# Requesting a row tile before the store of the previous result, in the first mixture of a fused attention and mixture-of-experts kernel

## The diff under test

In the first mixture (s == 0), SP requests tile t+2 instead of t+1 in pass t of its loop, ahead of its wait for the result of tile t-1. The request for tile `ahead + 1` goes in front of the loop, ahead of the store of tile `ahead - 2`. The table of rows gets one more tile of rows, since one tile more is now requested than is used; SP waits for that tile at the end. The second mixture keeps its order.

```diff
-    rows = [nc.dram_tensor(f"rows_by_slot_{s}", [TILES * P, w], F32, kind="Internal").ap()
+    rows = [nc.dram_tensor(f"rows_by_slot_{s}", [(TILES + 1) * P, w], F32, kind="Internal").ap()
...
-                blank(rows[0], TILES * DM, 4 * DM, r - 1)
+                blank(rows[0][0:TILES * P], TILES * DM, 4 * DM, r - 1)
...
                 load_tile(ahead)
                 if s == 0:
+                    sp.wait_ge(z.tile_turned, ahead + 1)
+                    load_tile(ahead + 1)
                     store_tile(ahead - 2)
                 with sp.Fori(ahead, tiles) as t:
-                    load_tile(t + 1)
                     if s == 0:
+                        load_tile(t + 2)
                         store_tile(t - 1)
+                    else:
+                        load_tile(t + 1)
                 if s == 0:
                     store_tile(tiles - 1)
+                    sp.wait_ge(z.x_landed, 16 * tiles + 32)
+                    sp.sem_inc(passed, 1)
                     sp.wait_ge(z.y_stored, 16 * tiles + 16)
                     sp.sem_inc(z.all_stored, 1)
```

More of the change, by code:

```diff
@@ L618, in _ @@
                     load_v(2 * r + j - 1, 1 - j)
-                blank(rows[0], TILES * DM, 4 * DM, r - 1)
+                blank(rows[0][0:TILES * P], TILES * DM, 4 * DM, r - 1)
             load_v(HEADS - 1, 1)
             for target, width, size, start in (
-                    (rows[0], TILES * DM, 4 * DM, HEADS // 2 - 1), (rows[1][0:SPARE * P], SPARE * WIDE, 4 * WIDE, 0),
+                    (rows[0][0:TILES * P], TILES * DM, 4 * DM, HEADS // 2 - 1), (rows[1][0:SPARE * P], SPARE * WIDE, 4 * WIDE, 0),
                     (hidden_out[NT * P:], (TILES - NT) * DM, 4 * DM, 0),
```

## What the kernel has to compute

```python
for e in range(E):                      # E = 8 experts; x is 1536 x 512, F = 1024
    for k in range(2):
        mask = top2[:, k] == e
        h = np.maximum(x[mask] @ w1[e], 0.0)
        out[mask] += top2_w[mask, k, None] * (h @ w2[e])
```

## Where the time went without the edit

| what | value |
|---|---|
| median of 3 executions | 944.85 us (943.21 to 945.9) |
| span of the profiled execution | 937.8 us |
| TensorE matmul (PE) busy | 845.2 us, 90% |
| GpSimd (POOL) busy | 568.9 us, 61% |
| VectorE (DVE) busy | 535.7 us, 57% |
| ScalarE (ACT) busy | 374.5 us, 40% |
| chain that ended last, PE | 75% |
| chain that ended last, DMA | 4% |
| row tile requests (line 665) | 37, 256 KB each, median 3.3 us from issue to landing |

### Profiler output for the unedited kernel

How to read it: one execution, slowest core, us unless ns; L and a number is a source line. 1 busy time by engine, 2 the same in 40 slices (tenths; PEclk the granted TensorE clock), 3 DMA queues, 4 the chain that set the end, 5 groups by cost and what they waited for, 6 DMA issues and landing times.

```text
span 937.8 us, 16758 instructions
## 1 busy us (share of the span) xinstructions
PE 845.2 (90%) x4655; PEld 707.8 (75%) x4656; DVE 535.7 (57%) x978; ACT 374.5 (40%) x630; POOL 568.9 (61%) x383
## 2 busy tenths in 40 slices
PE   4899999999993699999999999999946699999994
PEld 4688888888882588788887787888734488888883
DVE  5888888888875444454454455445326444455541
ACT  2878878887773311411111111111444023443110
POOL 7675665757603888944444444444880787998474
PEclk9999999999997799999999999999977699999998
DMA  7634445263796566744434333434672665676422
GB/s 164 175 106 107 114 121 144 59 162 104 319 386 225 187 239 245 239 151 160 134 117 140 124 134 134 135 129 143 198 259 100 147 212 193 229 237 207 132 95 108
DMA packets 78210, 157.36 MB, mean 168 GB/s; under 512 B 27876, under 2 KB 28644, under 8 KB 75494
## 3 DMA queue, kind: packets, MB, share of 16 engines
q1 hardware_dynamic: 44742, 67.86, 23.6%
q10 hardware_dynamic: 26624, 67.12, 21.5%
q0 software_dynamic: 6816, 22.04, 7.0%
HBM read 107.66 MB, written 49.33 MB: 167 GB/s over the span
## 4 chain that ended last, share of the span: by engine, by line
PE 75%; POOL 6%; DVE 5%; issue 5%; DMA 4%; ACT 3%; SPq 1%; ACTq 0%; DVEq 0%; POOLq 0%
PE banks L1478 15%; PE banks L1480 15%; PE banks L1479 15%; PE banks L1310 5%; PE banks L1328 4%; PE banks L1329 3%; PE banks L1493 3%; PE banks L1301 3%; PE banks L1302 3%; POOL arena L801 3%; PE banks L1278 3%; DMA tokens_and_shared<-rows_by_slot 2%; PE banks L1467 2%; PE banks L1340 2%; POOL tokens_and_shared L332 2%
## 5 line engine op out<-in xcount | busy, mean ns | idle before, releaser
L801 POOL TENSOR_TENSOR arena<-raw_ring,arena 128x1024 fp32r<-128x1024 f32 x128 | 303.2, 2402 | 191.7 <-ACT arena L996 190.9
L996 ACT ACTIVATE arena<-raw_ring 128x1024 fp32r<-128x1024 f32 x128 | 133.8, 1058 | 416.6 <-PE banks L1480 212.2
L1478 PE MATMUL banks<-arena,split_x 128*128 x352 | 143.0, 406 | 5.3 <-DVE split_x L516 4.4
L1478 PE MATMUL banks<-arena,split_h 128*128 x352 | 142.1, 404 | 6.2 <-DVE split_h L549 3.3
L1480 PE MATMUL banks<-arena,split_x 128*128 x352 | 139.8, 397 | 0.0
L1479 PE MATMUL banks<-arena,split_x 128*128 x352 | 139.6, 396 | 0.0
L1480 PE MATMUL banks<-arena,split_h 128*128 x352 | 137.8, 392 | 0.0
L1479 PE MATMUL banks<-arena,split_h 128*128 x352 | 137.6, 391 | 0.0
L522 DVE TENSOR_SCALAR tokens_and_shared<-banks 128x512 f32<-128x512 f32 x88 | 60.7, 690 | 108.3 <-PE banks L1480 92.8
L1150 DVE TENSOR_TENSOR arena<-banks,arena 128x384 fp32r<-128x384 f32 x192 | 99.1, 543 | 20.4 <-ACT arena L924 20.4
L1144 DVE TENSOR_REDUCE top<-banks 128x1 f32<-128x768 f32 x96 | 91.1, 949 | 19.8 <-PE banks L1302 18.9
(11 more groups left out here) (206 smaller groups left out, 1397.2 us busy)
## 6 DMA issues: line engine op xcount, KB each, us to landing
raw_ring<-in_moe_w ACTq DMA_DIRECT2D x128, 512.0 KB
tokens_and_shared<-rows_by_slot SPq DMA_DIRECT2D x37, 256.0 KB, 3.3
rows_by_slot<-arena SPq DMA_DIRECT2D x8, 1024.0 KB
raw_ring<-in_q SPq DMA_DIRECT2D x40, 192.0 KB, 3.6
raw_ring<-in_k SPq DMA_DIRECT2D x40, 192.0 KB, 4.0
results_by_slot<-tokens_and_shared SPq DMA_DIRECT2D x29, 256.0 KB
rows_by_slot<-arena SPq DMA_DIRECT2D x5, 1028.0 KB
results_by_slot<-arena SPq DMA_DIRECT2D x5, 1024.0 KB
```

The source lines that it names most:

```text
L801: gp.tensor_tensor(arena[:, lo:lo + PIECE], ring[:, slot * PIECE:(slot + 1) * PIECE], arena[:, hi:hi + PIECE].bitcast(F32), ALU.subtract). ...
L996: act.activation(arena[:, hi:hi + PIECE], ring[:, slot * PIECE:(slot + 1) * PIECE], ACT.Copy).then_inc(w_high, 1)
L1478: pe.matmul(out_ap, left[:, 0, tile], hi, start=(b == 0), stop=False)
```

## Forecast, written ahead of the run

The prediction took TensorE to bound the first mixture, at 12.26 us per undisturbed tile, with late row tiles breaking the rhythm. Costly waits of 4.07 + 3 x 1.46 = 8.5 us off 944.85 gave 936.3 us, between 932.5 and 942.0.

## Timing with the edit

The edit saved 1.2% of the run time.

The changed kernel took 932.15 us (929.84 to 932.58, 4 runs) beside 944.03 us (941.62 to 945.9, 4 runs) for the kernel before, measured beside it: a ratio of 0.9878, 95% interval 0.9855 to 0.9902, or 11.9 us less. The profiled spans are closer than that: 930.3 against 937.8 us, 7.5 less.

The account below looks back on a forecast made before the run.

Parts of the forecast that it names:

- sat on the result of the tile before: First mixture, SP's order: buffer free at 570.92, request out at 578.28; the change sends it 7 us earlier, covering even 6.28 us.
- The feared collision with the weights: First mixture: earlier transfers and their 256 KB delay weight pieces, TensorE waits for those; about 949 us; slower by over 0.3%: 0.03.
- The price of a late tile: First mixture, TensorE: a late tile costs more than its wait, as matmuls restart slowly; 4.07 us first, 1.46 us later.
- The sum: First mixture, six waits for row tiles: four taken as costly, 4.07 + 3 x 1.46 = 8.5 us.
- two waits as nearly free: First mixture: of the transpose's six waits for its row tile, the two not counted in the 8.5 us.
- That what follows moves forward as a whole: Second mixture: its gathers on GpSimd start when TensorE's results are stored, so everything after should move forward as a whole.
- 944.85 - 8.5: Whole kernel: the 8.5 us of costly waits taken off 944.85 us, giving 936.3 us.

## Looking back

### Why the prediction was right in its mechanism and short in its size

**The main cause.** In the kernel before, TensorE, which sets the pace of the first mixture, waited for row tiles that landed late, and every such wait cost more than its length: the step around an idle time of 0.49 us took 1.44 us too much, that around 1.43 us took 3.89. The change sends each request as soon as the buffer is free, and TensorE no longer waits there. In the profiled executions the stretch from the first transpose of hidden values to the result that releases the next mixture's gathers fell from 318.96 to 309.10 us. Of the 9.86 us, 9.79 are seven steps that had been longer than the undisturbed 12.27 us; five of them, 9.51 us, held a wait for a row tile. With the longer table, the unused tile and the final wait alone, and the old order, the kernel took 938.41 us beside 936.64 for the kernel before (ratio 1.0012, 0.9994 to 1.0029), so nothing else of the change matters.

**That the request left late because SyncE (SP), which issues the requests and the stores, sat on the result of the tile before: right.** Before, a request left 7.4 us after the transpose had freed the buffer and had 4.46 us to land. Now it leaves 0.18 us after and has 11.65 us. When the request was instead held until 0.58 us later than before, but placed ahead of the store, the kernel took 941.78 us, 5 us more than the kernel before beside it. The same run answers the question whether the store in front in the same queue is to blame: it was behind the request there, and the tiles were late all the same. Whether the store lengthens a transfer isn't shown: two late ones took 4.5 us each where 4.9 and 5.25 had been seen, but the longest took 6.63 where 6.28 had been seen.

**What makes a transfer long: not named in the prediction, and shown in the main.** With the weight pieces of six experts cut from 512 to 64 KB, and the old order, the steps stayed at 12.27 us until full pieces, those of the second mixture, were under way again; then three steps were too long. The transfer that had taken 6.28 us took 3.1. Tiles and weights are issued by different engines, yet the weights slow the tiles. Not every tile that meets full pieces is late: in one trace of the old order seven of eleven landed in 3.4 to 3.6 us beside them, and what singles out the late ones is open. The Trainium skill, in "DMA: Bandwidth & Descriptors", section "Issuing engines are not separate DMA queues", says that transfers started by ScalarE, SyncE and GpSimd run on the same 16 engines and interleave; the trace agrees, with the weights at 63.7% of the engines' time and SP's transfers at 24.8% while the tile took 6.28 us.

**The feared collision with the weights: it costs the first mixture nothing.** The rival was that earlier requests would delay weight pieces until TensorE waited for those. In the first mixture of the changed kernel no step behind the first was longer than 12.27 us. Row tiles still took up to 5.6 us to land there (5.8 in its second trace), but there is room for 11.65.

**The price of a late tile: about right.** The sum took 4.07 us for the first late tile and three times 1.46 us for later ones, 8.5 us in all, and two waits as nearly free. Step by step these were 3.89, 1.65, 1.79 and 1.44 us, together 8.77: the term for the later tiles was taken from the cheapest of them. Of the two waits taken as free, one (0.23 us long) came with a step 0.74 us too long, so it wasn't free. The other, 1.26 us long in the last tile, cost TensorE 1.79 us, more than the sum's usual price. It came out free only because it lay behind the result that releases the gathers, where GpSimd set the pace; the prediction hadn't seen that, and was lucky. Two steps without a wait add 0.28, and that gives 9.79 against 8.5 us.

**That what follows moves forward as a whole: nearly.** The result that releases the gathers was stored 8.84 us earlier and the first product of the next router began 8.56 us earlier. Then 1.3 us was lost at one tile of the second mixture. Its row tile was late, since the request was held until the rows had been scattered, and GpSimd's split of a weight piece ended 0.2 us later still.

**The step that was mis-sized** is the last one, "944.85 - 8.5": a loss read from one profiled execution was taken off the median of others. The profiled execution had a span of 937.8 us. A launch adds some 1.9 us (932.25 us for a span of 930.3), so it was an execution of about 939.7 us, below all four timed ones of the kernel before (941.62 to 945.9). Between the two profiled executions the change was worth 7.5 us, near the 8.5 of the sum; between the medians it was worth 11.9 and, in a later measurement, 12.4 us. The kernel before also differs from one measurement to the next, with medians of 944.03, 936.64 and 940.55 us, the last two on two different chips; on which chip its trace was taken isn't known. The two traces of the old order had 8.4 and 9.8 us of excess. What the slower executions lost beyond that lies in no trace. It may be further late tiles, or a fall of the clock behind more of them, since the edge is narrow (below); that is argued and not shown. So 8.5 us was forecast where 11.9 us was gained, and the measured 932.15 us lies 0.35 us below the stated range of 932.5 to 942.0. Part of that is the start of the sum: with a fourth execution the median before was 944.03 and not 944.85 us. Applied to 944.85, the measured ratio of 0.9878 gives 933.3, just inside the range.

**How the gain divides** is known only roughly. With the loop early and the one request in front of it late, the kernel took 932.99 us, where the changed kernel took 928.12 and the kernel before 940.55. By these medians the loop brought 7.6 and the first request 4.9 us, but the trace gives the tile behind that request 1.9 us. In the traces the rest of the difference, 2.1 of 4.0 us, lies behind the first mixture.

### What to carry to other kernels

When one sequencer issues both loads and stores, look at what it waits for between them: a load behind a wait for a result starts when the result is there, not when its buffer is free. Compare the time that a load has with its longest landing, not with its median; here 4.46 us against a median of 3.3 looked covered, and against 4.9 to 6.3 us it wasn't. Before a sum is made from one profile, set its span beside the timed runs: this one, launch included, lay some 4 us below the median, and the loss read from it was smaller than the gain between the medians. And ask of every wait whether the chain that ended last passes through it: one of the six here did not.

### What was unexpected in the hardware

A short wait can cost the clock. At the first late tile of the kernel before, TensorE was idle for 1.43 us, made four transposes, and was idle for 0.46 us more:

```profile
392.72 0.66 PE L1467 MATMUL banks<-ident,tokens_and_shared 128*128 128x128 f32 x4 [1.43 <-DMA tokens_and_shared<-rows_by_slot]
393.84 0.79 PE L1478 MATMUL banks<-arena,split_h 128*128 x1 [0.46 <-issue]
```

Its granted clock fell with that (stretch, its length, busy time of each engine with instructions, PEclk, DMA share, GB/s):

```profile
386.00:393.00 7.00, 5.57 (x27) 4.29 (x25) 3.63 (x6) 2.74 (x4) 6.39 (x4) 1.00 0.85 288
393.00:397.00 4.00, 3.54 (x12) 2.64 (x11) 1.38 (x2) 2.00 (x2) 4.00 (x2) 0.59 0.63 209
397.00:401.00 4.00, 4.00 (x19) 3.27 (x18) 0.00 (x0) 1.06 (x1) 4.00 (x3) 0.98 0.65 217
```

From 394 to 396 us alone it was 0.50, which is the level of 1.2 GHz, and the matmuls there start 0.43 us apart instead of 0.23. Eight steps of them took 397.29 - 393.84 = 3.45 us where the first eight behind a late tile at full clock took 1.94: the clock took about 1.5 of the 3.89 us that this tile cost. TensorE had been at full clock and nearly always busy before it. In the two other traces whose tile at this place was that late, with 1.32 and 2.46 us idle, the clock fell to 0.50 as well. In the kernel with only the loop early, at the same tile with 0.85 us of wait and 0.55 us behind the transposes, the granted clock stayed at 1.00 and the cost was 1.89 us:

```profile
386.00:393.00 7.00, 6.43 (x33) 5.12 (x31) 4.49 (x7) 2.56 (x3) 6.71 (x3) 1.00 0.79 260
393.00:397.00 4.00, 3.16 (x15) 2.53 (x16) 1.55 (x3) 2.01 (x3) 3.30 (x2) 1.00 0.90 266
```

The length of the wait alone doesn't decide it. With only the first request early, the tile before was late, TensorE was idle for 1.54 + 0.37 us around its transposes, as long as the 1.43 + 0.46 us above, and the clock stayed at 1.00:

```profile
380.68 0.66 PE L1473 MATMUL banks<-ident,tokens_and_shared 128*128 128x128 f32 x4 [1.54 <-DMA tokens_and_shared<-rows_by_slot]
381.70 0.49 PE L1484 MATMUL banks<-arena,split_h 128*128 x1 [0.37 <-issue]
380.00:384.00 4.00, 2.95 (x14) 2.36 (x15) 1.38 (x2) 1.61 (x3) 4.00 (x3) 1.00 0.70 222
```

That step took 2.38 us too much, beside 3.89 with the fall of the clock. What decides between the two isn't shown.

Also unexpected was how narrow the edge is. With a request 0.27 us nearer to the store, and landings of at most 4.3 us, the excess of the later tiles fell to 0.95 us in a profile.
